# Widths of the matmul units in a mixture-of-experts stage, and the norm products of the first token group by blocks of columns

**Profile.** One profiled execution on the slowest core, in us unless ns is written; L12 is line 12 of the kernel. 1 busy time (PEld: TensorE's weight loads), 2 busy tenths in 40 slices (PEclk: granted clock), 3 DMA queues, 4 the chain that ended last, 5 costly groups with the idle time before them and its releaser, 6 DMA issues.

```text
span 715.3 us, 14977 instructions
## 1 busy us (share of the span) xinstructions
PE 655.4 (92%) x6360; PEld 425.5 (59%) x6370; DVE 371.5 (52%) x658; ACT 297.9 (42%) x506; POOL 405.1 (57%) x246
## 2 busy tenths in 40 slices
PE   3899999999998459999999789999999999999997
PEld 0256666666676459999999774444444444444442
DVE  6778888898973844554456544332222222222321
ACT  1355655655655036766668844131131111221112
POOL 5278768777878487998889955553131111131112
PEclk8699999999999689999998679999999999999999
DMA  6985576585396169776778990000000000010001
GB/s 169 244 196 121 150 199 124 132 213 117 75 312 262 45 193 255 283 285 238 238 275 299 310 352 4 1 0 1 0 33 27 0 1 1 0 60 1 0 1 59
DMA packets 59427, 94.38 MB, mean 132 GB/s; under 512 B 30208, under 2 KB 34432, under 8 KB 58336
## 3 DMA queue, kind: packets, MB, share of 16 engines
q1 hardware_dynamic: 57440, 87.12, 41.9%
q0 software_dynamic: 1920, 6.31, 2.3%
HBM read 76.98 MB, written 6.30 MB: 116 GB/s over the span
## 4 chain that ended last, share of the span: by engine, by line
PE 76%; DVE 12%; DMA 3%; POOL 3%; ACT 2%; issue 2%; another core or an unknown queue 1%; SPq 1%; POOLq 0%; DVEq 0%; ACTq 0%
PE psum L828 9%; PE psum L826 9%; PE psum L827 9%; PE psum L836 4%; PE psum L837 4%; PE psum L838 4%; PE psum L591 3%; PE psum L755 3%; PE psum L756 3%; PE psum L774 3%; PE psum L757 3%; PE psum L775 3%; PE psum L776 3%; PE psum L605 3%; PE psum L606 2%; DVE psum L1116 2%
## 5 line engine op out<-in xcount | busy, mean ns | idle before, releaser
L1463 POOL TENSOR_TENSOR s_lo<-sv,s_hi 128x512 bf16<-128x512 f32 x36 | 41.7, 1157 | 197.2 <-ACT s_hi L882 197.0
L1381 POOL TENSOR_TENSOR probs_lo<-probs 128x768 bf16<-128x768 f32 x80 | 118.6, 1491 | 61.1 <-ACT probs L920 60.7
L1415 POOL TENSOR_TENSOR low<-ring 128x4096 bf16<-128x4096 f32 x19 | 132.9, 7016 | 16.2 <-DMA ring<-in_moe_w 16.2
L920 ACT ACTIVATE probs<-psum 128x384 f32<-128x384 f32 x192 | 92.6, 490 | 72.6 <-PE psum L606 70.0
L828 PE MATMUL psum<-y,low 128*128 128x512 bf16 x288 | 109.2, 379 | 0.0
L827 PE MATMUL psum<-y,ring 128*128 128x512 bf16 x288 | 109.1, 379 | 0.0
L826 PE MATMUL psum<-y,ring 128*128 128x512 bf16 x288 | 109.1, 379 | 0.0
L1338 DVE TENSOR_TENSOR gp<-psum,inv_at 128x512 f32<-128x512 f32 x36 | 24.9, 691 | 149.7 <-PE psum L828 145.8
L1116 DVE TENSOR_REDUCE psum<-psum 128x1 f32<-128x768 f32 x96 | 88.5, 960 | 15.2 <-PE psum L591 14.5
L1032 ACT ACTIVATE sig<-gp 128x512 f32<-128x512 f32 x36 | 22.7, 630 | 137.7 <-DVE gp L1338 137.7
L774 PE MATMUL psum<-hT,ring 128*128 128x0 bf16 x320 | 68.6, 234 | 4.0 <-POOL low L1415 2.5
(11 more groups left out here) (202 smaller groups left out, 1496.8 us busy)
## 6 DMA issues: line engine op xcount, KB each, us to landing
ring<-in_moe_w SPq DMA_DIRECT2D x20, 2048.0 KB, 8.7
pair_in<-in_qk SPq DMA_DIRECT2D x8, 1152.0 KB, 5.8
head<-in_qk SPq DMA_DIRECT2D x16, 384.0 KB
head<-in_qk SPq DMA_DIRECT2D x32, 192.0 KB, 5.3
head<-pair_in SPq DMA_DIRECT2D x32, 192.0 KB, 3.7
value<-in_v SPq DMA_DIRECT2D x16, 192.0 KB, 5.6
ring<-in_moe_w_gate SPq DMA_DIRECT2D x4, 768.0 KB, 9.5
ring<-in_moe_w_val SPq DMA_DIRECT2D x4, 768.0 KB, 10.8
```

The lines of the kernel that those rows point to most:

```text
L920: nc.scalar.activation(probs[h % 2][:, t, half * HALF:(half + 1) * HALF], bank(ST_BANK + n % 2)[:, 0:HALF], ACT.Exp, scale=SCALE).then_inc ...
L1381: G.tensor_tensor(probs_lo[par][:, t, :], probs[par][:, t, :], probs_up[par][:, t, :], ALU.subtract)\
L1415: G.tensor_tensor(low[k % RING][:, :], ring[k % RING][:, :], upper[k % RING][:, :, 1], ALU.subtract)\
```

**Old kernel.**

| | before |
| --- | --- |
| time, median of 3 runs | 714.94 us |
| time of the profiled execution | 717.1 us |
| span of the profiled execution | 715.3 us |
| TensorE matmuls busy | 655.4 us (92%) |
| GpSimd busy | 405.1 us (57%) |
| VectorE busy | 371.5 us (52%) |
| ScalarE busy | 297.9 us (42%) |
| mean granted TensorE clock | 0.955 of full |

**Computes.**

```python
# attention with hash buckets (2 x 8 heads, 768 tokens each, head_dim 64) gives x: 1536 tokens x 512
logits = x @ w_gate                       # 8 experts
expert_idx = np.argmax(logits, axis=1)
for e in range(8):
    mask = expert_idx == e
    h = np.maximum(x[mask] @ w1[e], 0.0)  # 512 -> 1024
    ye = h @ w2[e]                        # 1024 -> 512
    out[mask] = gate_w[mask, None] * ye
...
rms = np.sqrt(np.mean(x * x, axis=-1, keepdims=True) + 1e-06)
xn = x / rms * rms_g
g = xn @ w_gate                           # 512 -> 1536
silu = g * (1.0 / (1.0 + np.exp(-g)))
return silu * (xn @ w_val) @ w_out        # 1536 -> 512
```

**Change tried.** Every unit is now at least 64 columns wide (`WMIN`), and the first-layer products of the two spill units at least 112 (`WIDE`), for which two more shape registers and table entries are made; units without tokens had a width of 1 before. The four widths of the spill units are read during units 4 to 7. `token_norms` runs the four blocks of columns in the outer loop and the token tiles in the inner one, and in the first group each block waits for its own output block of the last unit, in place of one wait for all four.

```diff
+WMIN, WIDE = 64, 112
...
-            widths = [pe.shape_register(u) for u in range(BLOCKS)]
+            widths = [pe.shape_register(u) for u in range(BLOCKS + OVER)]
...
-                n = pe.value_load(table[0:1, T_COUNT + u:T_COUNT + u + 1], min_val=1, max_val=WMAX)
+                n = pe.value_load(table[0:1, T_COUNT + u:T_COUNT + u + 1], min_val=WMIN, max_val=WMAX)
...
-                o = bank(m % 4).shape_from_register(widths[u])
+                width = widths[u if u < E else u + OVER]
+                o = bank(m % 4).shape_from_register(width)
...
-                    xh, xl = x_hi.shape_from_register(widths[u]), x_lo.shape_from_register(widths[u])
+                    xh, xl = x_hi.shape_from_register(width), x_lo.shape_from_register(width)
...
             for u in range(2, BLOCKS):
-                if u >= E:
-                    take_width(u)
+                if E - 2 * OVER <= u < E:
+                    take_width(u + 2 * OVER)
...
             def token_norms(c):
-                for t in range(GT):
-                    cols = slice((GT * c + t) * P, (GT * c + t + 1) * P)
-                    o = bank(4 + c)[:, t * P:(t + 1) * P]
-                    for j in range(KD):
-                        mm(o, y_hi[:, j, cols], y_hi[:, j, cols], start=(j == 0), stop=False)
+                for j in range(KD):
+                    if c == 0:
+                        pe.wait_ge(ylo_ready, KD * (BLOCKS - 1) + j + 1)
+                    for t in range(GT):
+                        cols = slice((GT * c + t) * P, (GT * c + t + 1) * P)
+                        o = bank(4 + c)[:, t * P:(t + 1) * P]
+                        mm(o, y_hi[:, j, cols], y_hi[:, j, cols], start=(j == 0 and t == 0), stop=False)
                         mm(o, y_hi[:, j, cols], y_lo[:, j, cols], start=False, stop=False)
-                        last = mm(o, y_lo[:, j, cols], y_hi[:, j, cols], start=False, stop=(j == KD - 1))
+                        last = mm(o, y_lo[:, j, cols], y_hi[:, j, cols], start=False, stop=(j == KD - 1 and t == GT - 1))
                 last.then_inc(gram_ready, 1)
...
-            pe.wait_ge(ylo_ready, KD * BLOCKS)
             for c in range(ROUNDS):
                 token_norms(c)
...
-            V.tensor_scalar(table[0:1, T_COUNT:T_COUNT + E], count[0:1, :], float(WMAX), 1.0, ALU.min, ALU.max)\
+            V.tensor_scalar(table[0:1, T_COUNT:T_COUNT + E], count[0:1, :], float(WMAX), float(WMIN), ALU.min, ALU.max)\
                 .then_inc(width_ready, 1)
...
-                own.link(V.tensor_scalar(width, width, float(WMAX), 1.0, ALU.min, ALU.max))
+                own.link(V.tensor_scalar(width, width, float(WMAX), float(WMIN), ALU.min, ALU.max))
+                wide = tabf[:, T_COUNT + BLOCKS + n:T_COUNT + BLOCKS + n + 1]
+                own.link(V.tensor_scalar(wide, width, float(WIDE), None, ALU.max))
```

**Forecast.** It took GpSimd's last two weight splits, then TensorE's outputs(9) and norms, to bound the expert stage's end; savings of 2.2 us (likelier, two to one) or 4.8 us averaged near 3 us, giving 711.9 us, range 709.3 to 714.6.

**Effect.** The edit hardly moved the run time (-0.29%).

| | before | after |
| --- | --- | --- |
| median time | 713.17 us (8 runs, 711.62 to 716.01) | 711.29 us (8 runs, 709.96 to 713.5) |
| ratio after to before | | 0.9971, 95% interval 0.9958 to 0.9985 |
| span of the profiled execution | 715.3 us | 708.5 us |
| mean granted TensorE clock | 0.955 | 0.982 |

The account below looks back on a forecast made before the run.

Parts of the forecast that it names:

- GpSimd's splits of the last two weight items: End of the expert stage: they take 13.99 us from 395.54 and outputs(9) starts only when they are done, at 409.58.
- The likelier of its two cases: Clock falls before outputs(9), whose matmuls take 5.1 us; norms need 7.8 us, ending about 2.2 us sooner; held two to one.
- whatever the wider products do to TensorE before 409.5 us is off the path: Before outputs(9): wider products cost nothing there, as long as the last weight item lands before its split can start.
- the pace of ScalarE and VectorE: Hidden blocks of spill units: about 0.6 us a block; 12 matmuls of 112 columns, 0.56 us at full clock, roughly fit under.
- The saving of 3 us: End of the expert stage through the norms: the mean saving over both clock cases, giving 711.9 us.
- The other case: Clock stays up before outputs(9), which ends at 412.1; norms end near 419.8, 4.8 us sooner; the less likely, one to two.
- the half clock in the norms, 2.3 us: Norm products after outputs(9): about 44 of 144 run at 107 ns in place of 54, a loss of 2.3 us.
- The way to the other side: Clock falls in hidden(8), last item's slot frees 4 us later, end slips about 2.5 us to 717.4; slower given 0.07.

Follow-up runs that it names:

- the gap filled: The kernel after the change, with outputs(8) made at least 160 columns wide: 711.47 us against 712.11 for the kernel before, ratio 0.9997.

**Why the prediction was right in its number and where its reasons missed.**

The prediction was 711.9 us, 0.4% under the 714.94 us that stood as the time before, with a range of 709.3 to 714.6. The kernel took 711.29 us, a ratio of 0.9971 to a median before of 713.17. By ratio the gain was 0.3%, inside the range. It set out two cases: a clock that falls ahead of the last unit's output products, and one that stays up. The first, which it held for the likelier, came about; but one of its steps missed, and its saving was too large.

**The main cause.** The gain is that TensorE stops waiting for the last output block of the last unit. Before, it idled 2.01 us until all four blocks were through ScalarE and VectorE; now each part of the first group of norm products waits for its own block only. With this part of the change alone the kernel ran at 0.9960 of the time before (interval 0.9945 to 0.9974), and the idling was 0.29 us. In its trace the norms began 3.01 us after the last unit's output products had begun, in place of 4.73. From the start of the next-to-last split to the last norm product that trace is 2.49 us shorter than the one before: 1.72 us by this earlier start, and 0.77 us by a clock that came back sooner after it. The new order of the loops alone makes nothing faster, as at full clock the norms take 7.99 us in either order. With the widths alone the ratio was 0.9997 (0.9986 to 1.0008).

**Where the change acts.** The prediction said that GpSimd's splits of the last two weight items set when the last products can start, and that what comes after lies on the path. This holds: in all eight traces the output products of the last unit, outputs(9), started within 0.1 us of the end of the last split.

**The likelier of its two cases.** It said that the clock would fall in the roughly 4 us of idling ahead of outputs(9), so that the 64-column products take 5.1 us instead of 2.6, fill the gap, and leave the norms to the full clock. The trace shows these: 4.41 us of idling, clock 0.50, 5.1 us, and norms of 8.28 us in place of 10.44, nearly all at full clock. The Trainium skill, "TensorE: Matmul & The Clock Gate", section "Back-to-back issue gap", gives about 25 ns from one matmul to the next as the floor for 1 to 64 columns at full clock. The 1-column products at full clock agree (25 ns each from 395.84 us in the trace with the norms alone); those of 64 columns took 29 ns at full clock, which is more than the page's figure. At half clock the step was 27 ns with 1 column and 53 ns with 64, so widening to 64 is cheap here only while the clock is up.

**The step that missed: "whatever the wider products do to TensorE before 409.5 us is off the path".** It had the condition that the last item still lands before its split can start, and the condition did not hold. With 112 columns GpSimd waited 0.38 to 1.00 us for that load in all five traces; with 64 or 1 it did not wait. Two things add up in the traces. First, the slot of the last item comes free later: the 96 first-layer products of unit 8, which the queue waits for, took 4.76 us with 112 columns in place of 4.52 with 1, so they did not quite fit under the pace of ScalarE and VectorE as the prediction had it, and the last item was issued 4.80 us after the one before it in place of 4.52. Second, its transfer takes longer: 11.5 to 12.1 us from issue to landing, against 10.0 and 10.4 in the two kernels with 1 column. The second part does not hang on 112: with the hidden products at 64 the transfer took 11.4 us and landed at about 398.1 us, just as the split ahead of it ended. In all six kernels with wider hidden products the clock stayed up in the output products of unit 7, which took 6.65 us in place of 8.9 and so freed their slot sooner; the first gate weights were issued 11.3 to 11.5 us after the next-to-last expert item in place of 13.5, while the last one was still on its way. That the two transfers slow each other down is likely, but no run kept them apart. The wider products thus acted on the path from before 409.5 us after all.

**The term that was too large.** The saving of 3 us was the mean, weighted two to one, of 2.2 us for the case that came and 4.8 us for a clock that stays up. From the start of the next-to-last split to the last norm product the traces give 29.21 us before and 27.95 and 27.94 us with the change: 1.3 us, that is 1.8 and 2.1 us on the products less 0.5 and 0.8 us on the late load. The other case would not have given 4.8 us either. With TensorE kept at work through the gap the clock did stay at 1.00, but the norms then waited 1.65 us for ScalarE and VectorE, as ScalarE scaled the gate weights first; products and norms together were 2.55 us shorter than before, in place of 4.8, and only 0.6 us more than with the change was left in the trace. The measured ratio was 0.9997, no better than before the change, and why it was not lower stays open.

**Where it gave the credit.** It counted the loss by the half clock in the norms, 2.3 us (2.45 by the traces), as what there was to win. The widths do win it, but they pay the same again: the norms gain 2.45 us and start 2.22 us later in the kernel with the widths alone. It put the two parts into one sum and so did not see that the split wait carries all of it.

**The base.** The 714.94 us was a median of three, and in 23 and 24 later runs the kernel before came to 712.11 and 712.73. The number was hit partly since a gain that was taken too large was subtracted from a base that was too high.

**The way to the other side**, a clock that still falls in the first-layer products of unit 8 and a slot that comes free 4 us later, did not occur: the clock was 1.00 there in each of the six traces with wider hidden products, and the last item was issued 0.3 us later.

Not settled: whether the widths cost time beside the new order of the norms. The traces point that way for 112 (27.9 us with the whole change, 26.7 with the norms alone, 26.1 with the hidden products at 64), and the ratios point the same way (0.9971 and 0.9977 against 0.9960 and 0.9962), but their intervals overlap, and each trace is a single execution.

**What to carry to other kernels.**

A wait for several results at once, ahead of work that needs them one by one, is worth splitting; this was the whole gain here. Padding small matmuls to keep TensorE's clock up paid in none of the kernels here, neither where the padded work ran at half clock (ratio 0.9997 with the widths alone) nor where it ran at full clock and the next work waited for another engine (0.9997 with the gap filled). Before padding, ask where the engine idles just before it, and what the longer products hold back, buffers above all. Measure a change of some tenths of a per cent between two marks inside the trace as well, since two profiled executions may differ by several times as much elsewhere.

**What the runs showed of the hardware that was not expected.**

The clock's return did not come at a fixed delay after TensorE got busy. Read from the windows, it came 5.1 us after the norms began before the change (at 419.4 us), about 3.6 us after with the change to the norms alone, 5.7 us after the last unit's output products began with the whole change, and about 2.7 us after with the hidden products at 64 columns. That is a spread of 3 us of low clock, or by estimate 1.5 us of time, between kernels that differ little; it may be one reason why a single trace ranks two kernels otherwise than their medians do.

During bursts of 12 matmuls of 64 columns, one burst every 0.6 us, the clock stood at 1.00 in the first-layer products of unit 8 (window 384 to 386 us with 64 columns). During the same bursts at 1 column it fell: 0.69 in the window from 388 to 390 us of the kernel before, 0.50 in the next.
